# Bringing an expert's first block of tokens to TensorE: rows gathered in the last phase, the newest six tiles added by products with a selection matrix

## The edit

The last down phase finds the tokens of the first expert block one step earlier, and leaves the last six tiles (12 to 17) out of that list. GpSimd gathers the rows of tiles 0 to 11 in that phase, from the parts of `y_rows` that are already stored; a slot whose token is in tiles 12 to 17 gets the row of zeros. VectorE builds `pick`, for each of the six tiles a matrix of 128 tokens by 336 slots with a one where the token has that slot. When the six tiles come out of TensorE, ScalarE copies them to SBUF and rounds each (`yH`), VectorE subtracts (`yL`), and TensorE adds `yH` times `pick` and `yL` times `pick` into the four banks that hold the turned gathered rows. The turning is done by plain products with the identity in place of transposes. The dummy products are gone. All six tiles are stored by SyncE, and only the gather for the second expert block waits for them. The records of tiles 6 to 17 are scattered behind the last step. The rows of tiles 12 to 17 in `y_rows` are filled with zeros at the start of the MLP.

```diff
--- before.py
+++ after.py
@@ -111,11 +111,14 @@
         c_stack = ExitStack()
         xg = sb_in(c_stack, "xg", [GROUP, GROUPS, DM])
+        sel_stack = ExitStack()
+        pick = sb_in(sel_stack, "pick", [P, FRESH, SLOTS], F32R)
+        sel_stack.close()
         yo = sb_in(c_stack, "yo", [GROUP, GROUPS, DM])
+        h2H = sb_in(c_stack, "h2H", [P, 2, SLOTS], F32R)
+        h2L = sb_in(c_stack, "h2L", [P, 2, SLOTS], F32R)
         xgH = sb_in(c_stack, "xgH", [P, 2 * KD, SLOTS], F32R)
         xgL = sb_in(c_stack, "xgL", [P, 2 * KD, SLOTS], F32R)
-        h2H = sb_in(c_stack, "h2H", [P, 2, SLOTS], F32R)
-        h2L = sb_in(c_stack, "h2L", [P, 2, SLOTS], F32R)
         GCOLS = GROUPS + 1
         row_no = sb_in(c_stack, "row_no", [P, GROUP])
...
@@ -453,13 +462,14 @@
                     sp.dma_start(rows, y_sb[:, (2 * blk + a) * TPH:(2 * blk + a + 1) * TPH, :]).then_inc(s_ystore, 16)
             def store_tile(t):
-                sp.dma_start(y_rows[t * P:(t + 1) * P, :], y_sb[:, t, :]).then_inc(s_ystore, 16)
+                sp.dma_start(y_rows[t * P:(t + 1) * P, :], y_sb[:, t, :]).then_inc(s_ylate, 16)
             for n in range(2, 4):
                 weights1_up(n)
             sp.wait_ge(s_norm, BATCH)
             for c in range(PIECES):
                 sp.dma_start(w_t[:, c].rearrange("p k h -> p (k h)"), plane(w_out_t, c)).then_inc(s_wt, 16)
+            sp.dma_start(y_rows[TOK - FRESH * P:TOK + 1, :], c_zero).then_inc(s_pad, 16)
             for blk in range(BLOCKS):
                 n0 = blk * F1
                 for f in range(F1):
@@ -492,12 +502,10 @@
             sp.wait_ge(s_dL, LAST0 + 10)
             for f in range(2):
                 weights2_down(f, f)
-            for j in range(TPH):
-                sp.wait_ge(s_y, TILES - 2 * TPH + j + 1)
-                store_tile(TILES - 2 * TPH + j)
-            for j in (1, 2):
-                sp.wait_ge(s_ylast, j)
-                store_tile(TILES - TPH + j)
+            sp.wait_ge(s_pad, 32)
+            for t in range(TILES - FRESH, TILES):
+                sp.wait_ge(s_y, t + 1)
+                store_tile(t)
             sp.wait_ge(s_plan, 1)
             nb = sp.value_load(nblocks[0:1, 0:1], min_val=1, max_val=MAXB)
             with sp.Fori(0, nb) as j:
@@ -660,8 +668,17 @@
                         in_=rec[:, t, :], in_offset=None,
                         bounds_check=TABLE - 1, oob_is_err=False).then_inc(s_scat, 16)
-            AT_F = {5: range(0, 1), 6: range(1, 3), 7: range(3, 5), 8: range(5, 7), 9: range(7, 9)}
-            EARLY = TILES // 2 + 3
+            def gather_first(gs):
+                pool.wait_ge(s_ids, 1)
+                pool.wait_ge(s_ystore, 16 * 2 * (BLOCKS - 1))
+                for g in gs:
+                    pool.indirect_dma_start(
+                        out=xg[:, g, :], out_offset=None, in_=y_rows,
+                        in_offset=bass.IndirectOffsetOnAxis(ap=first_ids[:, g:g + 1], axis=0),
+                        bounds_check=TOK, oob_is_err=False).then_inc(s_first[g], 16)
+            AT_F = {5: range(0, 1), 6: range(1, 3), 7: range(3, 5), 9: range(5, 6)}
             for blk in range(BLOCKS):
...
@@ -685,9 +702,13 @@
                     if last and f == 5:
                         gates()
                         pool.wait_ge(s_pad, 32)
+                    if last and f == F1 - 4:
+                        gather_first((0, 1))
+                    if last and f == F1 - 3:
+                        gather_first((2,))
                     if last and f in AT_F:
                         scatter_records(AT_F[f])
-            scatter_records(range(TILES // 2, EARLY))
+            scatter_records(range(6, TILES))
             def load_record(row):
@@ -719,18 +740,10 @@
             pool.wait_ge(s_plan, 1)
             nb = pool.value_load(nblocks[0:1, 0:1], min_val=1, max_val=MAXB)
             row = pool.value_load(plan[0:1, 1, 1:2], min_val=0, max_val=EXPERTS * REGION)
-            pool.wait_ge(s_ids, 1)
-            pool.wait_ge(s_ystore, 16 * (2 * BLOCKS - 2 + 2 * TPH))
-            for g in range(GROUPS):
-                pool.indirect_dma_start(
-                    out=xg[:, g, :], out_offset=None, in_=y_rows,
-                    in_offset=bass.IndirectOffsetOnAxis(ap=first_ids[:, g:g + 1], axis=0),
-                    bounds_check=TOK, oob_is_err=False).then_inc(s_first[g], 16)
-            pool.sem_inc(s_issued, 1)
-            scatter_records(range(EARLY, TILES))
             pool.wait_ge(s_scat, 16 * TILES)
             load_record(row)
             pool.dma_start(rec_cur[:], table[0:SLOTS, :].rearrange("(p g) c -> p g c", g=GROUPS)).then_inc(s_rec0, 16)
+            pool.wait_ge(s_ylate, 16 * FRESH)
             gather(0)
             with pool.Fori(1, nb) as j:
                 row = pool.value_load(plan[0:1, 1, bass.ds(j + 1, 1)], min_val=0, max_val=EXPERTS * REGION)
@@ -1043,6 +1056,13 @@
                 V.scalar_tensor_tensor(out=first_ids[:], in0=ids[:, 0:GROUPS], scalar=float(P),
                                        in1=id_low[:], op0=ALU.mult, op1=ALU.add).then_inc(s_ids, 1)
+            def pick_slots(g):
+                t = slice(TILES - FRESH, TILES)
+                dve.wait_ge(s_match, 5)
+                V.tensor_tensor(pick[:, :, g * GROUP:(g + 1) * GROUP], in_rowB[:, t, :],
+                                in_col[:, t, g:g + 1].to_broadcast([P, FRESH, GROUP]), ALU.mult).then_inc(s_pick, 1)
             PE_ = [1, PLAN, EXPERTS]
             def plan_counts():
@@ -1087,12 +1107,14 @@
                     slot_match(1)
                 if (f, half) == (6, 1):
                     slot_match(2)
-                if (f, half) == (7, 0):
+                if (f, half) == (7, 1):
+                    find_ids()
+                if (f, half) == (8, 0):
                     plan_counts()
-                if (f, half) == (7, 1):
+                if (f, half) == (8, 1):
                     plan_rows()
-                if (f, half) == (9, 0):
-                    find_ids()
+                if f >= 9 and 2 * f + half - 18 < GROUPS:
+                    pick_slots(2 * f + half - 18)
             for blk in range(BLOCKS):
                 n0 = blk * F1
@@ -1114,17 +1136,22 @@
                         route_step(f, 1)
-            for j in (1, 2):
-                dve.wait_ge(s_tile, j + 1)
-                V.tensor_copy(y_sb[:, TILES - TPH + j, :], banks[:, DOWN[1][j], :]).then_inc(s_ylast, 1)
-            def tails_x(j, n, bank=5, ring=2):
+            def low_y(i):
+                dve.wait_ge(s_yH, i + 1)
+                V.tensor_tensor(yL[:, i % TPH, :], y_sb[:, TILES - FRESH + i, :], yH[:, i % TPH, :].bitcast(F32),
+                                ALU.subtract).then_inc(s_yL, 1)
+            for i in range(TPH):
+                low_y(i)
+            def tails_x(j, n, at=(5, 6, 5, 6)):
                 par = (j + n) % 2
                 for k in range(KD):
                     dve.wait_ge(s_xgH, j * KD + (n * KD + k + 1))
-                    src = banks[:, bank + k % ring, 0:SLOTS].rearrange("p (o n) -> p o n", o=1)
+                    src = banks[:, at[k], 0:SLOTS].rearrange("p (o n) -> p o n", o=1)
                     V.tensor_tensor(xgL[:, bass.ds(par * KD + k, 1), :], src,
                                     xgH[:, bass.ds(par * KD + k, 1), :].bitcast(F32), ALU.subtract).then_inc(s_xgL, 1)
             def split_up(j, n):
@@ -1138,11 +1165,12 @@
                 V.tensor_tensor(wL[:, n % 2, DM:W2COLS], wraw[:, n % 2, DM:W2COLS],
                                 wH[:, n % 2, DM:W2COLS].bitcast(F32), ALU.subtract).then_inc(s_2Ld, 1)
-            dve.wait_ge(s_issued, 1)
             split_up(0, 0)
             split_up(0, 1)
             split_down(0, 0)
-            tails_x(0, 0, FIRST_X, KD)
+            for i in range(TPH, FRESH):
+                low_y(i)
+            tails_x(0, 0, FIRST_X)
             dve.wait_ge(s_plan, 1)
             nb = dve.value_load(nblocks[0:1, 0:1], min_val=1, max_val=MAXB)
@@ -1451,21 +1479,33 @@
                     up_step(n0 + f)
                 for f in range(F1):
                     down_step(n0 + f, blk)
-                for j in range(TPH):
-                    take_y(blk, 0, j)
-            act.wait_ge(s_tile, 1)
-            S.activation(y_sb[:, TILES - TPH, :], banks[:, DOWN[1][0], :], ACT.Copy).then_inc(s_y, 1)
-            act.wait_ge(s_y, TILES - 2)
-            act.dma_start(y_rows[(TILES - TPH) * P:(TILES - TPH + 1) * P, :], y_sb[:, TILES - TPH, :]).then_inc(s_ystore, 16)
-            def heads_x(j, n, bank=5, ring=2, ks=range(KD)):
+                if blk < BLOCKS - 1:
+                    for j in range(TPH):
+                        take_y(blk, 0, j)
+            def keep_y(i):
+                act.wait_ge(s_tile, i + 1)
+                S.activation(y_sb[:, TILES - FRESH + i, :], banks[:, DOWN[i // TPH][i % TPH], :], ACT.Copy).then_inc(s_y, 1)
+            def high_y(i):
+                act.wait_ge(s_y, TILES - FRESH + i + 1)
```

(71 more changed lines are left out.)

## What the kernel has to compute

```python
x = attn(q, k, v)                              # (2304, 512)
xn = x / sqrt(mean(x * x) + 1e-6) * rms_g
y = (silu(xn @ w_gate) * (xn @ w_val)) @ w_out # (2304, 512), d_ff 1536
e_idx = argmax(y @ w_gate2, axis=1)            # one of 8 experts for each token
for e in range(8):
    mask = e_idx == e
    h = relu(y[mask] @ w1[e])                  # 512 -> 1024
    out[mask] = gate * sigmoid(own logit) * (h @ w2[e])
```

## The kernel as it stood

| | |
|---|---|
| median of 3 runs | 821.55 us |
| profiled execution | 822.57 us, span 820.2 us |
| PE busy | 787.5 us (96%) |
| DVE, ACT, POOL busy | 457.3, 431.9, 439.1 us |
| chain that ended last, by engine | PE 83%, POOL 7%, DMA 4%, issue 2% |

### Profiler output for the unedited kernel

The page is one execution under the profiler, slowest core; times in us unless marked ns, Lnnn a source line. Parts: engine busy times, 40 slices in busy tenths (PEclk is TensorE's granted clock), DMA queues, the critical chain, the costliest instruction groups (busy, mean ns, idle before and its releaser), DMA issues.

```text
span 820.2 us, 15049 instructions
## 1 busy us (share of the span) xinstructions
PE 787.5 (96%) x5037; PEld 693.5 (85%) x5037; DVE 457.3 (56%) x806; ACT 431.9 (53%) x845; POOL 439.1 (54%) x437
## 2 busy tenths in 40 slices
PE   6998899999999999999999999969999999999995
PEld 6887798997889999788999977748888888888884
DVE  3489665674556677442667636324545555545453
ACT  3566655665665566566556535414554545545543
POOL 2579986796767879675777526641123112211221
PEclk9999999999999999999999999979999999999998
DMA  9984341222211242221124022425455555564552
GB/s 308 337 272 153 111 173 54 76 78 78 64 40 52 78 155 76 80 65 38 53 78 154 27 64 78 88 89 181 147 159 175 163 174 167 162 196 146 157 180 92
DMA packets 49003, 102.88 MB, mean 125 GB/s; under 512 B 7617, under 2 KB 8899, under 8 KB 48550
## 3 DMA queue, kind: packets, MB, share of 16 engines
q1 hardware_dynamic: 43430, 90.35, 34.6%
q0 software_dynamic: 4944, 10.96, 4.4%
q10 hardware_dynamic: 576, 0.89, 0.3%
HBM read 92.71 MB, written 10.40 MB: 126 GB/s over the span
## 4 chain that ended last, share of the span: by engine, by line
PE 83%; POOL 7%; DMA 4%; issue 2%; DVE 1%; ACT 1%; SPq 0%; POOLq 0%; DVEq 0%; ACTq 0%
PE banks L1635 9%; PE banks L1637 9%; PE banks L1636 9%; PE banks L1697 6%; PE banks L1864 5%; PE banks L1866 5%; PE banks L1699 5%; PE banks L1865 5%; PE banks L1698 5%; PE banks L1619 5%; PE banks L1621 5%; PE banks L1620 5%; POOL AL L576 2%; PE banks L1734 2%; PE banks L1566 1%
## 5 line engine op out<-in xcount | busy, mean ns | idle before, releaser
L1635 PE MATMUL banks<-BH,AH 128*128 128x384 f32 x504 | 170.6, 338 | 4.1 <-ACT p_m L1302 2.6
L1637 PE MATMUL banks<-BH,AL 128*128 128x384 f32 x504 | 168.6, 334 | 0.0
L1636 PE MATMUL banks<-BL,AH 128*128 128x384 f32 x504 | 168.5, 334 | 0.0
L1635 PEld LDWEIGHTS banks<-BH,AH 128*128 128x128 f32 x504 | 94.6, 188 | 11.5 <-issue 5.0
L576 POOL TENSOR_TENSOR AL<-s_ab,AH 128x1024 fp32r<-128x1024 f32 x36 | 88.7, 2465 | 25.1 <-ACT AH L1256 25.1
L1636 PEld LDWEIGHTS banks<-BL,AH 128*128 128x128 f32 x504 | 94.7, 188 | 0.1
L1637 PEld LDWEIGHTS banks<-BH,AL 128*128 128x128 f32 x504 | 94.6, 188 | 0.0
L1697 PE MATMUL banks<-dH,hidH 128*128 128x512 f32 x216 | 85.5, 396 | 1.4 <-DVE hv L911 0.9
L1698 PE MATMUL banks<-dL,hidH 128*128 128x512 f32 x216 | 84.3, 390 | 0.0
L1699 PE MATMUL banks<-dH,hidL 128*128 128x512 f32 x216 | 84.3, 390 | 0.0
L590 POOL TENSOR_TENSOR dL<-wraw,dH 128x256 fp32r<-128x256 f32 x72 | 59.3, 845 | 44.5 <-ACT dH L1272 44.2
(11 more groups left out here) (194 smaller groups left out, 1646.9 us busy)
## 6 DMA issues: line engine op xcount, KB each, us to landing
wraw<-w_moe SPq DMA_DIRECT2D x168, 256.0 KB, 3.0
wraw<-w_moe SPq DMA_DIRECT2D x36, 512.0 KB, 3.6
vr<-v_rows SPq DMA_DIRECT2D x15, 320.0 KB, 4.8
qt<-q_t SPq DMA_DIRECT2D x16, 288.0 KB, 5.3
kt<-k_t SPq DMA_DIRECT2D x15, 288.0 KB, 4.3
kr<-k_rows SPq DMA_DIRECT2D x16, 256.0 KB, 3.3
hid<-w_out_t SPq DMA_DIRECT2D x3, 1024.0 KB, 9.4
y_rows<-y_sb SPq DMA_DIRECT2D x4, 768.0 KB, 6.8
```

The source lines that it names most:

```text
L1635: mm(to, wh, bh, start=first and k == 0, stop=False, skip_group_check=True)
L1636: mm(to, wh, bl, start=False, stop=False, skip_group_check=True)
L1637: i = mm(to, wl, bh, start=False, stop=k == 1, skip_group_check=True)
```

## A guess before measuring

TensorE was taken to bound the kernel everywhere but at the seam before the first expert product. Starting experts 7.5 us earlier, full clock 1.9 us and fewer matching products 0.3 us gave -9.7 us: 811.9 us, range 809.8 to 815.5.

## Timing with the edit

The edit hardly moved the run time (-0.48%).

The changed kernel takes 817.66 us (median of 5 runs, 817.12 to 818.42), the kernel before in the same session 821.15 us. The ratio is 0.9952, 95% interval 0.9941 to 0.9963: faster by 3.5 us. Forecast were 811.9 us and a range of 809.8 to 815.5, so it lies 2.2 us above the range. The profiled execution has a span of 816.0 us.

A forecast was written before the change was run, and what follows sets the result against it.

The forecast's parts named there:

- TensorE to be the bound everywhere but at the seam: Whole kernel: TensorE bounds it except between the last down product and the first expert product, 18.2 us, where the change acts.
- The extra rows of zeros: MLP: they might stall its weights, one of two ways to about 824 us; no term in the -9.7 us.
- the strongest way to the other side: Scatters and later gather delay the second expert block over 10 us, or zero rows stall MLP weights: 824 us; slower 0.03.
- the sum: Whole kernel: expert products 7.5 us earlier, full clock 1.9 us, fewer matching products some 0.3 us, together -9.7 us.
- 2.3 us for turning: Before the first expert product: 12 turning products of 112 columns in float32, about 0.19 us each, 2.3 us in all.
- 7.4 us for the products with the selection matrix: Before the first expert product: 48 products with `pick` of 336 columns at 0.155 us, 7.4 us.
- 1.0 us for the parts made by ScalarE and VectorE: Before the first expert product: 0.5 us for a late part, 0.5 us for the first high and low part.
- ScalarE and VectorE kept ahead: From about 525.5 us: ScalarE's nine copies at about 0.6 us, beside three weight copies, keep just ahead of the products.
- 7.5 + 1.9 = 9.4: First expert products: start 7.5 us earlier, about 539.2, and 1.9 us more from full clock as TensorE no longer idles.
- six fewer matching products: Matching products: six fewer of them save some 0.3 us.
- the gather for the second expert block would stay hidden: Second expert block: gather later, behind twelve scatters, but rows wanted only some 29 us after the first expert product.

## Looking back

### Why the prediction was right in its direction and wrong in its size

**The main cause.** The change was forecast at 811.9 us and takes 817.66. The gain at the seam between the last down product and the experts came in full, and about 5 us of it were given back 430 us earlier. There the change writes 769 rows of zeros (1538 KB) behind three loads of 1 MB at the start of the MLP, and the weights issued behind them at 101.56 us land after 11.45 us; in the kernel before, weights issued at the same place land after 7.77 us. TensorE waits 4.07 us for what is made of them, where it waited 0.41 us before, and its next nine products run at half clock and take 3.04 us (114.31 to 117.35) in place of 1.70. That is 3.7 + 1.3 = 5.0 us. Counted from the same product of the first MLP step to the first down product it is 5.06 us (186.93 - 89.77 = 97.16 in place of 181.77 - 89.67 = 92.10). With that write moved into the second block and nothing else changed, the kernel took 811.69 us, 6.0 us less than with the write in its place (the kernel before read 821.15 us beside the one and 822.8 us beside the other). With the write issued two steps later in the same block it took 812.36 us, and with the write alone put into the kernel before, that one took 826.97 us in place of 822.8, 4.2 us more.

**The step that failed.** The forecast took TensorE to be the bound everywhere but at the seam. The extra rows of zeros were named, as part of the strongest way to the other side, for about 824 us, but in the sum they stood at nothing, and no reason was given for that. They cost 5.1 us, and with this term the same sum would have given 817.0 us. The mechanism at the seam was the right one; the term for the write was missing. The profile of before had its price within reach, for TensorE was not the bound in that stretch: VectorE, the first to read those weights, already waited 1.65 us for them (at 109.26 us), and TensorE 0.41 us behind it, with 3 MB of loads ahead of them and the DMA engines at a share of 1.01 from 102 to 106 us. There was no slack for another 1.5 MB. At the 419 GB/s which the engines moved there, 1538 KB (1.57 MB) are an estimated 3.8 us, close to the 3.7 us by which those weights landed later (11.45 - 7.77).

**The seam.** Forecast were 10.7 us from the end of the down products to the first expert product (2.3 us for turning, 7.4 us for the products with the selection matrix, 1.0 us for the parts made by ScalarE and VectorE), and 10.55 us were measured. The turning products took 2.6 us (533.75 to 536.35), the 48 products 7.5 us, and the last high and low part 0.5 us. So the total came nearer than its parts, with 0.3 us too little for turning and 0.5 us too much for the high and low parts. ScalarE and VectorE kept ahead, as said. Counted to the first product of the expert's second layer, which takes in the clock, it went from 552.34 - 528.46 = 23.88 us to 548.11 - 533.75 = 14.36 us: 9.5 us less, where 7.5 + 1.9 = 9.4 were forecast. The two parts of it, the shorter chain and the whole clock, were seen in the traces and not tried one by one.

**The last down phase.** A saving of 0.3 us was forecast for six fewer matching products; the matching went from 1.09 us to 0.78. The forecast had no term for anything else in this phase. A wait of 0.48 us for GpSimd at 510.71 us went as well. In its place TensorE waits for VectorE at 525.26 us, 0.88 us behind its pace. VectorE makes the plan and the selection matrix there between the hidden parts, and one instruction of the plan over 16 elements took 1.33 us, from 522.33 on. GpSimd ran two subtractions that read SBUF from 522.18 to 523.62. With the last five of the plan's instructions two half-steps later (a step of the phase has two halves) and the matrix one half-step later, the wait was gone and the stretch from the matching to the last down product was 1.06 us shorter (17.38 us in place of 18.44). The slow instruction was still there and took 1.35 us, so the wait went because the hidden part no longer stood behind the whole plan. Together the phase is about even (-0.3 - 0.5 + 0.9). With the seam at -9.5 us and the write at +5.1 us the sum is -4.3 us; the MLP of the changed kernel's profiled execution started 0.1 us later, and the spans of the two profiled executions differ by 4.2 us (820.2 and 816.0). The Trainium skill's page "SBUF — State Buffer", section "Who interferes with whom", says that a VectorE instruction with two inputs in SBUF contends with a GpSimd instruction that reads SBUF. The trace agrees: the instruction took 1.33 us and ended at 523.66 us, 0.04 us behind GpSimd's pair. In the kernel before, where only its last 0.1 us fell beside such a pair, it took 0.50 us.

**Later gathers.** That the gather for the second expert block would stay hidden was right. Its rows are issued from 554.86 to 557.70 us, and TensorE turns the first of them at 571.78 us without a wait.

**The queue.** Issued by ScalarE on a queue of its own in the same stretch, the write left the kernel at 817.06 us. In the profiled execution, the fastest of six, the write landed after 9.4 us in place of 14.6, and the three 1 MB loads of the other queue took 11.6 us in the median in place of 9.4. The Trainium skill's page "DMA: Bandwidth & Descriptors", section "Queues, rings and completion order", says that each DMA engine takes turns between the queues it has work for. The trace agrees, in that the loads of one queue got slower as the other's transfer got its share.

### What to carry to other kernels

Price every transfer that a change adds at the place where it stands, however far from the change's purpose: look for the first compute that waits on that queue behind it, and for whether it waited already. A transfer of no urgency belongs behind the next step's loads; here twelve microseconds, or two MLP steps, made the difference between 5 us and nothing. A chain of store, gather and turn can be shortened by adding the newest rows with a selection matrix, and its price can be forecast from the columns and the pace of the products around it.

### What the runs showed of the hardware that was not expected

- A write of 1538 KB from DRAM to DRAM took 14.6 us to land behind 3 MB on the same queue, 9.0 us in the second block and 7.0 us two steps (12 us) on. In the last two places it cost the kernel nothing that the traces show.
- After 4.07 us of idle time the next nine products of TensorE ran at half pace, and the granted clock of the stretch from 114 to 118 us was 0.57. With the write alone in the kernel before, after 3.31 us of idle time, the products first ran 1.6 us at nearly full pace and then ten of them at half pace. With a wait of 0.41 us at the same place, in the kernel before, the clock stayed at 1.00.
- A VectorE instruction over 16 elements took 1.33 us beside two GpSimd subtractions, and one that builds part of the selection matrix took 2.66 us where its two sisters took 0.85. With the matrix built half a step later, all three took 0.85 to 0.87 us.
- Ahead of the write of zeros and of all the new work, the same product of the first MLP step starts at 89.67 us in the kernel before, 89.77 in the changed one, 87.70 with the zeros on ScalarE's queue and 92.52 with the plan split. So executions differ by up to 4.8 us at the start of the MLP, for a reason that stays open, which is why parts of the kernel were compared by the distance between two of its own instructions.
